# Scores ahead of values, and maxima ahead of the copy of rows, in a fused attention and feed-forward kernel

### Which function is being tuned?

```python
# attention, for each chunk c of 32 queries, B=4, H=8, S=768, D=64
k_full = concat([mem_k, k[:, :, l_start:r_end]]); v_full = concat([mem_v, v[:, :, l_start:r_end]])
scores = scale * q_c @ k_full.T
a = exp(scores - max(scores)); a = a / (sum(a) + 1e-9)
out[c] = a @ v_full
# x: 4 x 768 x 512
gate = sigmoid(sum(conv_w[k] * xp[:, k:k + S, :] for k in range(5)))
x = (gate * (x @ w_val)) @ w_out
xn = (x - mu) / sqrt(var + 1e-6) * g_ln
y = x + relu(xn @ w_ch1) @ w_ch2          # hidden size 2048
```

### What was edited?

In each burst TensorE now issues the 64 matmuls of `qk` before the 32 of `pv`, and VectorE runs `maxes` before `x_to_sbuf`. ScalarE's and GpSimd's lists and the loads stay as they were: ScalarE still rounds the copied rows before it takes the exponentials.

```diff
@@ TensorE, main loop
                     up(t, s)
+                    if s in qk_at(t):
+                        qk(qk_at(t)[s])
                     if s in pv_at(t):
                         pv(pv_at(t)[s])
-                    if s in qk_at(t):
-                        qk(qk_at(t)[s])
@@ VectorE, main loop
                     relu_lo(t, s)
+                    if s in qk_at(t):
+                        maxes(qk_at(t)[s])
                     if s in pv_at(t):
                         x_to_sbuf(pv_at(t)[s])
-                    if s in qk_at(t):
-                        maxes(qk_at(t)[s])
```

### Where does the old version spend its time?

How to read it: one execution, slowest core, us unless ns; L and a number is a source line. 1 busy time by engine, 2 the same in 40 slices (tenths; PEclk the granted TensorE clock), 3 DMA queues, 4 the chain that set the end, 5 groups by cost and what they waited for, 6 DMA issues and landing times.

```text
span 762.1 us, 14091 instructions
## 1 busy us (share of the span) xinstructions
PE 742.3 (97%) x5904; PEld 664.6 (87%) x5904; DVE 387.5 (51%) x779; ACT 220.9 (29%) x396; POOL 157.6 (21%) x147
## 2 busy tenths in 40 slices
PE   5989999999999999999999999999999999999998
PEld 4868888889988898889988899888998889889997
DVE  4855863656436664466535664355742655123112
ACT  3755643232212322123222132213231122112110
POOL 4747654211110112111120111101121111100000
PEclk9999999999999999999999999999999999999999
DMA  9637664564234532456233642335423432225341
GB/s 330 207 126 232 211 208 166 165 209 152 89 120 153 186 118 84 138 172 203 84 104 118 207 155 86 123 113 190 153 84 103 153 110 84 84 88 170 117 138 70
DMA packets 37870, 110.56 MB, mean 145 GB/s; under 512 B 4528, under 2 KB 4656, under 8 KB 37808
## 3 DMA queue, kind: packets, MB, share of 16 engines
q1 hardware_dynamic: 37808, 109.67, 43.6%
HBM read 94.97 MB, written 14.68 MB: 144 GB/s over the span
## 4 chain that ended last, share of the span: by engine, by line
PE 91%; DVE 4%; issue 2%; POOL 1%; DMA 1%; ACT 1%; SPq 0%; DVEq 0%; POOLq 0%
PE z L414 12%; PE acc L414 12%; PE z L416 12%; PE z L415 11%; PE acc L416 11%; PE acc L415 11%; PE m L414 5%; PE m L416 5%; PE m L415 5%; PE m L479 3%; PE scores L431 2%; DVE gate_xn L887 1%; DVE z L887 1%; PE scores L556 1%; DMA gate_xn<-in_k_t 1%
## 5 line engine op out<-in xcount | busy, mean ns | idle before, releaser
L921 DVE SCALAR_TENSOR_TENSOR hid_lo<-z,hid_hi 128x384 fp32r<-128x384 f32 x128 | 71.4, 558 | 278.6 <-ACT hid_hi L723 278.3
L414 PE MATMUL z<-xt_hi,w_hi 128*128 128x384 f32 x512 | 174.3, 340 | 2.0 <-DVE xt_lo L916 1.4
L416 PE MATMUL z<-xt_hi,w_lo 128*128 128x384 f32 x512 | 173.0, 338 | 0.0
L415 PE MATMUL z<-xt_lo,w_hi 128*128 128x384 f32 x512 | 172.6, 337 | 0.0
L723 ACT ACTIVATE hid_hi<-z 128x384 fp32r<-128x384 f32 x128 | 62.9, 491 | 353.1 <-PE z L416 353.1
L414 PE MATMUL acc<-w,hid_hi 128*128 128x512 f32 x384 | 153.5, 400 | 0.3 <-issue 0.3
L416 PE MATMUL acc<-w,hid_lo 128*128 128x512 f32 x384 | 151.5, 395 | 0.0
L415 PE MATMUL acc<-w,hid_hi 128*128 128x512 f32 x384 | 151.4, 394 | 0.0
L414 PEld LDWEIGHTS z<-xt_hi,w_hi 128*128 128x128 f32 x512 | 96.7, 189 | 9.1 <-DVE xt_lo L916 1.7
L415 PEld LDWEIGHTS z<-xt_lo,w_hi 128*128 128x128 f32 x512 | 96.8, 189 | 5.2
L416 PEld LDWEIGHTS z<-xt_hi,w_lo 128*128 128x128 f32 x512 | 96.7, 189 | 0.3 <-issue 0.3
(11 more groups left out here) (135 smaller groups left out, 847.6 us busy)
## 6 DMA issues: line engine op xcount, KB each, us to landing
w<-w_kept SPq DMA_DIRECT2D x112, 512.0 KB, 3.3
k<-in_k_t SPq DMA_DIRECT2D x23, 384.0 KB, 5.4
w_kept<-w SPq DMA_DIRECT2D x16, 512.0 KB, 4.9
v<-in_v_w SPq DMA_DIRECT2D x20, 384.0 KB, 4.8
out_y<-y SPq DMA_DIRECT2D x24, 256.0 KB, 4.4
q<-in_q_t SPq DMA_DIRECT2D x23, 256.0 KB, 4.9
stage<-in_w SPq DMA_DIRECT2D x18, 256.0 KB, 5.0
y<-in_w SPq DMA_DIRECT2D x14, 256.0 KB, 3.9
```

What stands on the lines that cost most here:

```text
L414: pe.matmul(dst, sh, mh, start=first, stop=False)
L415: pe.matmul(dst, sh, ml, start=False, stop=False)
L416: return pe.matmul(dst, sl, mh, start=False, stop=last)
L921: dve.scalar_tensor_tensor(hid_lo[j % 2][:], z[:, j % 2, 0:TILE], 0.0, hid_hi[j % 2][:].bitcast(F32), ALU.max, ALU.subtract).then_inc(hidl ...
```

### What were the times without the change?

| What | Before |
| --- | --- |
| median of 3 runs | 763.0 us (762.91 to 764.82) |
| profiled execution: its time, its span | 763.92 us, 762.1 us |
| busy: TensorE, VectorE, ScalarE, GpSimd | 742.3, 387.5, 220.9, 157.6 us |
| chain that ended last, TensorE's share | 91% |
| granted TensorE clock, mean | 0.997 of full speed |
| VectorE: copy of rows, reduction to maxima, subtraction | 0.69 us each |
| ScalarE: rounding of the copied rows | 0.63 us |

### What was expected?

TensorE, busy 97% of the span, was taken to bound the kernel. About 1.3 us saved at the values, mostly lost at the gate with perhaps 0.3 us added, left 0.2 us net gain: 762.8 us, range 761.2 to 764.2 us.

### Faster or slower?

Change in run time: +0.19%.

The changed kernel took 764.25 us (median of 12 runs, 762.17 to 765.32) against 762.82 us for the kernel before (12 runs beside them, 761.40 to 764.82): a ratio of 1.0019, 95% interval [1.0011, 1.0028]. It is slower by some 1.4 us, where a gain of 0.2 us was forecast, and the time lies 0.05 us above the range.

What follows compares the result with a forecast made beforehand.

Steps and rivals of the forecast that it cites:

- the waits at the values: TensorE's two first-pass waits for VectorE's transposes, 1.6 us in all: scores put ahead fill about 1.3 us.
- nothing would be gained in later passes: Later passes: TensorE waited at no burst there, so no gain; the later copy of rows causes no wait either.
- the gain would be lost at the gate: First pass, gate wait at 91.31 us: most of the 1.3 us is lost, leaving 0.2 us of net gain.
- the time would change by less than 0.3%: Whole kernel: chance 0.84 of a time within 0.3%, 0.08 faster and 0.08 slower by more.
- An earlier TensorE only waits longer there: At the gate where TensorE already waits 0.94 us: coming earlier lengthens the wait, losing most of the 1.3 us.
- a gate later by up to 0.3 us: Second burst: maxima before the copy start the convolution near 81.6 instead of 81.33 us; 0.3 us may be added.
- The rival that the prediction named: Each of 21 bursts pays 0.15 us for shape changes, 3 us, giving 766.0 us; chance 0.08 of over 0.3% slower.

### Why was the prediction wrong?

**What was right.** The prediction said that the waits at the values, 1.08 and 0.53 us, would be filled by the scores, for about 1.3 us, and that nothing would be gained in later passes. Both held. The waits at the values fell from 1.6 us to 0.3 us. In the first pass, counted from its first matmul, TensorE reached the gate's wait 1.4 us earlier: at 37.5 us, against 38.9 us in a run that swapped only in the later passes and so had the first pass of before. Neither of these two executions had half the clock at the head of the pass, so they can be compared. It was also right that the gain would be lost at the gate that VectorE makes from the convolution, and that the time would change by less than 0.3%.

**The step that failed: "An earlier TensorE only waits longer there".** It took waiting to be free. The longer wait cost TensorE its clock, and that is the main cause of the slower time, 0.8 to 0.95 us of it; a later gate is the rest. The wait grew from 0.94 us to 3.11 us, and behind it the granted clock was 0.50 of full speed (1.2 GHz) for some 3 us: 12 matmuls took 3.7 us instead of 2.2 us. With 14 useless matmuls put into that wait, the wait fell to 0.77 us, the clock stayed at 1.00, the same 12 matmuls took 2.2 us, and the kernel took 762.77 us, against 763.64 us for a kernel measured beside it that made both swaps in the first pass alone and fell to half the clock. Counted over the executions of all runs, the mean granted clock reached 0.999 or more in 16 of 33 of the kernel before, in 8 of 11 with the change in the later passes alone, in 1 of 12 of the changed kernel, in 0 of 11 with the change in the first pass alone, in 4 of 11 with TensorE's swap alone, and in 7 of 11 with the wait filled. The mean doesn't tell where the clock fell; at the head of the first pass, ahead of anything that the change moves, it fell in 4 of the 6 profiled executions.

What it costs on the path is read from gate to gate. In the first pass TensorE waits for a first gate and, two blocks later, for another that ends at 105.06 us in the kernel before:

| kernel | first gate, us into the pass | from the first gate to the next | clock behind the wait |
| --- | --- | --- | --- |
| before | 40.83 | 13.75 | full |
| both swaps, wait filled | 41.42 | 13.75 | full |
| both swaps, first pass alone | 41.53 | 14.58 | half |
| TensorE's swap alone | 40.94 | 14.70 | half |
| both swaps, later passes alone | 39.84 | 13.74 | full |
| changed kernel | 40.63 | 14.70 | half |

(The first four lines are of executions whose clock was also at half for a while at the head of the pass; the last two are not. The first column is compared within these groups.) Half the clock costs 0.8 to 0.95 us of the path, less than the 1.5 us of the matmuls themselves, since a wait for GpSimd's share of the weights falls away behind slower matmuls: the matmul behind that wait, at 96.09 us before, starts 0.70 us after the one in front of it, and in the changed kernel 0.23 us.

The Trainium skill (TensorE: Matmul & The Clock Gate, Part 1) states that an idle TensorE falls to 1.2 GHz and comes back under sustained work, and that the moment varies from run to run. The traces agree: behind the same wait of 1.41 us at the head of the first pass the clock fell in 4 of 6 profiled executions, and behind the waits of 2.55 to 3.16 us in 3 of 3.

**The term that was mis-sized: a gate later by up to 0.3 us.** By the first column the gate came 0.6 to 0.8 us later: 41.42 and 41.53 us against 40.83 us, and 40.63 us against 39.84 us. With TensorE's swap alone it was 0.1 us. The prediction let the convolution start 0.3 us later and then take as long as before. What came was another thing: with both swaps and the wait filled, it began 30.42 us into the pass, 0.4 us earlier than the 30.85 us of before (the copy began at 28.4 us, against 28.5 us, since the earlier scores made up for the maxima), but the four taps on VectorE took 4.95 us instead of 3.65 us. Two things make the gate later.

The first is TensorE's own lead. ScalarE's rounding of the hidden columns waits for TensorE, ScalarE's share of the next weights stands behind it on ScalarE's list, and GpSimd's subtraction waits for that share. All of these come earlier when TensorE does, and GpSimd's subtraction then falls on the last tap. In the kernel before it starts when the taps are over:

```profile
84.11 0.49 ACT L723 ACTIVATE hid_hi<-z 128x384 fp32r<-128x384 f32 x1 [1.25 <-PE z L416]
84.36 0.62 DVE L887 SCALAR_TENSOR_TENSOR gate_xn<-x_raw,conv,gate_xn 128x384 f32<-128x384 f32 x1
85.20 1.30 POOL L1007 TENSOR_TENSOR w<-stage,w 128x512 fp32r<-128x512 f32 x1 [1.94 <-ACT w L654]
```

With TensorE's swap alone, VectorE's order as before:

```profile
80.04 4.84 DVE L887 SCALAR_TENSOR_TENSOR gate_xn<-x_raw,conv,gate_xn 128x384 f32<-128x384 f32 x4
...
82.09 0.49 ACT L723 ACTIVATE hid_hi<-z 128x384 fp32r<-128x384 f32 x1 [0.45 <-PE z L416]
...
83.15 1.74 DVE L887 SCALAR_TENSOR_TENSOR gate_xn<-x_raw,conv,gate_xn 128x384 f32<-128x384 f32 x1
83.18 1.29 POOL L1007 TENSOR_TENSOR w<-stage,w 128x512 fp32r<-128x512 f32 x1 [1.14 <-ACT w L654]
```

Counted from the start of the pass GpSimd starts 1.5 us earlier here (33.22 us against 34.72 us), and the last tap takes 1.74 us instead of 0.62 us. So the convolution, which began 0.8 us earlier than before, gave a gate 0.1 us later.

The second is VectorE's swap, and it costs some 0.5 us more, 41.42 us against 40.94 us. Before, VectorE took the maxima while ScalarE rounded the copied rows and made the first tap; now it takes them first and then idles 1.32 us for that tap. So with both swaps the convolution begins 0.3 us later than with TensorE's swap alone, and the longer taps are there too. Two executions with the full clock at the head of the pass show the same: the four taps took 4.93 us in the changed kernel, against 3.65 us in the run that left the first pass as it was. GpSimd in that stretch, first in the changed kernel, then in that run:

```profile
78.64 1.29 POOL L1023 TENSOR_TENSOR x_lo<-x_raw,x_hi 128x512 fp32r<-128x512 f32 x1 [1.76 <-ACT x_hi L674]
79.88 1.62 POOL L1002 TENSOR_TENSOR w_lo<-y,w_hi 128x512 fp32r<-128x512 f32 x1
82.08 1.64 POOL L1007 TENSOR_TENSOR w<-stage,w 128x512 fp32r<-128x512 f32 x1 [0.58 <-ACT w L654]
```

```profile
78.50 1.30 POOL L1027 TENSOR_TENSOR x_lo<-x_raw,x_hi 128x512 fp32r<-128x512 f32 x1 [0.75 <-ACT x_hi L676]
79.75 1.62 POOL L1006 TENSOR_TENSOR w_lo<-y,w_hi 128x512 fp32r<-128x512 f32 x1
83.33 1.29 POOL L1011 TENSOR_TENSOR w<-stage,w 128x512 fp32r<-128x512 f32 x1 [1.96 <-ACT w L656]
```

In the changed kernel GpSimd's third operation starts at 82.08 us, and the fourth tap beside it, from 82.61 us on, takes 1.53 us; the third tap, which began at 81.95 us, before that operation, takes 0.62 us:

```profile
81.95 0.62 DVE L887 SCALAR_TENSOR_TENSOR gate_xn<-x_raw,conv,gate_xn 128x384 f32<-128x384 f32 x1
...
82.61 1.53 DVE L887 SCALAR_TENSOR_TENSOR gate_xn<-x_raw,conv,gate_xn 128x384 f32<-128x384 f32 x1
```

In the other run GpSimd starts its third operation at 83.33 us, when the taps, 79.44 to 83.09 us, are over. The Trainium skill (SBUF — State Buffer, SBUF: two separate sides) states that VectorE's operations with two inputs from SBUF and GpSimd's take turns on a shared pair of ports. The taps agree, at 0.62 us alone and up to 1.74 us beside GpSimd. That the collision causes the longer taps is read from these overlaps; no run took GpSimd's work out of the stretch.

**The rival that the prediction named** was a cost of 0.15 us in each of the 21 bursts for the new order of matmul shapes. It isn't there: with both swaps in the later passes alone the kernel took 762.28 us, a ratio of 1.0004 [0.9996, 1.0013], and the stretch of later passes from the burst near 254 us to the one near 618 us took 364.05 us in it and in the kernel before alike.

**The sum.** The gate comes 0.6 to 0.8 us later and the clock costs 0.8 to 0.95 us, together 1.4 to 1.75 us in the first pass. Measured were 1.4 us (interval 0.8 to 2.1 us); the first pass alone gave a ratio of 1.0018 [1.0010, 1.0027]. Both parts reach the later passes: counted from the first matmul of the first pass, the burst near 254 us begins after 203.89 us before, 204.48 us with both swaps and the wait filled, and 205.43 us with both swaps in the first pass alone. The later gate is worth 0.6 us there; the 0.95 us more of the last are half the clock, 0.83 us, and a gate that was 0.1 us later still. In the measured times the first part alone can't be told from none: with the wait filled the ratio was 1.0006 [0.9997, 1.0015]. The 1.3 us that were saved at the bursts are wholly inside the wait for the gate: 0.94 us of before, 1.4 us by which TensorE comes earlier, and 0.8 us by which the gate comes later make 3.1 us.

### What carries over to other kernels?

Filling a wait of the bounding engine is worth nothing if another engine's chain sets its next wait: follow that chain to the next meeting point before counting the gain. On TensorE such a wait isn't even free, because time gathered from several short waits into one long one can bring half the clock to the work behind it. When two operations of an off-path engine are swapped, ask what ran beside each of them before: here the maxima had covered ScalarE's rounding and tap. And when the bounding engine comes earlier, ask what comes earlier with it: here GpSimd's subtraction moved into the convolution and slowed the chain that TensorE waited for.

### What had not been expected of the hardware

- In the three profiled executions with waits of 2.55, 3.11 and 3.16 us half the granted clock followed for some 3 us, and behind a wait of 1.41 us it followed in 4 of 6; behind the wait of 0.94 us before, or one of 0.77 us with matmuls in front of it, the clock stayed full. With TensorE's swap alone, whose profiled wait was 2.55 us, 4 of 11 executions had a mean clock of 1.000.
- A tap of the convolution on VectorE (128x384) took 0.62 us with GpSimd idle and 1.53 to 1.74 us with GpSimd's subtraction beside it, and GpSimd's own 128x512 subtraction went from 1.29 us to 1.64 us in the changed kernel.
